# The first MoE's gate and value products formed from seven products of quadrants

## What was changed

The first two feature tiles of each batch (the first pair) stay as they are. From the second pair on, two feature tiles by two halves of the 512 inputs form a 2x2 block matrix for the gate (w=0) and one for the values (w=1); the tokens by inputs form the other. Seven products of quadrants or sums of quadrants, each of 6 matmuls of 128x384, and sums of them give the four results. GpSimd makes the four sums of weight quadrants, ScalarE rounds the pieces and VectorE makes their low parts. VectorE also makes the sums of x, once per batch. Products p2, p3 and p7 are added by TensorE onto a product or a sum in the bank; ScalarE copies p1 and p5 out, VectorE adds, and writes c21, c22 and c12 back to banks, where sigmoid and the multiplications read them. The loops over feature tiles are unrolled. Helpers that only count semaphores are left out of the core of the diff here, with the cut of the result rows and of t1, and the loads.

```diff
+UP_PLAIN = 2
+UP_PAIRS = F1 // 2
+UP_ORDER = ["p1", "p6", "p2", "p4", "p5", "p7", "p3"]
+UP_SUMS = ["u2", "u3", "c21", "c22", "c12"]
+UP_TILES = ["c11", "c21", "c22", "c12"]
+UP_BANKS = {"p1": 0, "p2": 0, "c11": 0, "p5": 1, "p3": 1, "c12": 1, "p6": 2, "p7": 2, "c22": 2, "p4": 3, "c21": 3}
...
+        def up_pieces(i, w):
+            if w == 1:
+                return val_hi, val_lo
+            if i == 1:
+                return in_hi0, in_lo0
+            return tuple(x[:, :, :].rearrange("p s n -> p (s n)") for x in (w_hi, w_lo))
+        def up_bank(w, name):
+            return psum[:, 4 * w + UP_BANKS[name], 0:HALF]
...
+            def up_sums(b, i, w):
+                n = up_at(b, i, w)
+                pool.wait_ge(w_in[w], chunk_there(b, 2 * i + w))
+                if n % UP_SPLIT > 0:
+                    pool.wait_ge(uslo_ok, n)
+                elif b > 0:
+                    pool.wait_ge(inlo_ok, 2 * BLOCKS * b)
+                a11, a12, a21, a22 = (w_raw[:, w, m * PIECE:m * PIECE + PIECE] for m in range(4))
+                s1, s2, s3, s4 = (sums[:, m, :] for m in range(4))
+                nc.gpsimd.tensor_tensor(s1, a21, a22, ALU.add).then_inc(usum_ok, 1)
+                nc.gpsimd.tensor_tensor(s3, a11, a21, ALU.subtract).then_inc(usum_ok, 1)
+                pool.wait_ge(usum_ok, 4 * n + 1)
+                nc.gpsimd.tensor_tensor(s2, s1, a11, ALU.subtract).then_inc(usum_ok, 1)
+                pool.wait_ge(usum_ok, 4 * n + 3)
+                nc.gpsimd.tensor_tensor(s4, a12, s2, ALU.subtract).then_inc(usum_ok, 1)
...
+                up_sums(b, 1, 0)
+                for n, src in enumerate((xs[2], xs[0], xs[3])):
+                    x_sum_low(b, n, src)
+                s_lo_row(b, 0, F1 * b + 1, 0)
+                up_sums(b, 1, 1)
+                s_lo_row(b, 1, F1 * b + 2, 1)
+                for i in range(1, UP_PAIRS):
+                    if i > 1:
+                        if b > 0 and i == 5:
+                            pool.wait_ge(stored, 16 * NT * b)
+                        s_lo_pair(b, i - 1)
+                    for w in range(2):
+                        if i + 1 < UP_PAIRS:
+                            up_sums(b, i + 1, w)
+                        else:
+                            cut_w(w_count(b, UP_CHUNKS + w), w)
+                s_lo_pair(b, UP_PAIRS - 1)
...
+            def round_xs(b, n, src, count):
+                act.wait_ge(xs_ok, 8 * b + count)
+                nc.scalar.activation(ut_tile(n)[0], src[:, :, :], ACT.Copy).then_inc(uthi_ok, 1)
...
+            def up_quarters(b, i, w):
+                act.wait_ge(w_in[w], chunk_there(b, 2 * i + w))
+                if b + i > 1:
+                    act.wait_ge(uprod_ok, 7 * (up_at(b, i, w) - 1))
+                nc.scalar.activation(up_pieces(i, w)[0][:, 0:2 * PIECE], w_raw[:, w, 0:2 * PIECE], ACT.Copy)
+                nc.scalar.activation(up_pieces(i, w)[0][:, piece("a22")], w_raw[:, w, 3 * PIECE:4 * PIECE],
+                                     ACT.Copy).then_inc(uphi_ok, 1)
+            def up_round_sums(b, i, w):
+                act.wait_ge(usum_ok, 4 * (up_at(b, i, w) + 1))
+                nc.scalar.activation(up_pieces(i, w)[0][:, 3 * PIECE:7 * PIECE], sums[:, :, :].rearrange("p s n -> p (s n)"),
+                                     ACT.Copy).then_inc(uphi_ok, 1)
+            def up_keep(b, i, w, name):
+                if b + i > 1:
+                    act.wait_ge(ucomb_ok, ucomb_count(b, i, w, "c22") - 10)
+                act.wait_ge(uprod_ok, uprod_count(b, i, w, name))
+                nc.scalar.activation(up_kept[:, w, 0 if name == "p1" else 1, :], up_bank(w, name),
+                                     ACT.Copy).then_inc(ukeep_ok, 1)
+            def sigmoid(b, i, name):
+                if name == "c11":
+                    act.wait_ge(uprod_ok, uprod_count(b, i, 0, "p2"))
+                else:
+                    act.wait_ge(ucomb_ok, ucomb_count(b, i, 0, name))
+                if i > 1:
+                    act.wait_ge(sf_ok, s_count(b, i - 1, name))
+                nc.scalar.activation(of_tile(expg, name), up_bank(0, name), ACT.Sigmoid).then_inc(usig_ok, 1)
+            def s_high_row(b, i, row):
+                s_high(2 * i + row, row, s_count(b, i, "c22" if row else "c12"))
...
+                up_quarters(b, 1, 0)
+                first_sigmoid(b, 0)
+                up_round_sums(b, 1, 0)
+                round_xs(b, 0, xs[2], 7)
+                round_xs(b, 1, xs[0], 6)
+                round_xs(b, 2, xs[3], 8)
+                s_high(0, 0, S_TILES * b + 1)
+                first_sigmoid(b, 1)
+                round_t1(b)
+                s_high(1, 1, S_TILES * b + 2)
+                for i in range(1, UP_PAIRS):
+                    up_quarters(b, i, 1)
+                    up_keep(b, i, 0, "p1")
+                    up_round_sums(b, i, 1)
+                    if i > 1:
+                        s_high_row(b, i - 1, 1)
+                    sigmoid(b, i, "c11")
+                    if i > 1:
+                        s_high_row(b, i - 1, 0)
+                    up_keep(b, i, 0, "p5")
+                    sigmoid(b, i, "c21")
+                    sigmoid(b, i, "c22")
+                    up_keep(b, i, 1, "p1")
+                    sigmoid(b, i, "c12")
+                    if i + 1 < UP_PAIRS:
+                        up_quarters(b, i + 1, 0)
+                        up_round_sums(b, i + 1, 0)
+                    else:
+                        cut_w_hi(0, CHUNKS * b + UP_CHUNKS, up_ok, 4 * b + 2)
+                    up_keep(b, i, 1, "p5")
+                cut_w_hi(0, CHUNKS * b + UP_CHUNKS + 1, up_ok, 4 * b + 4)
+                for row in (1, 0):
+                    s_high_row(b, UP_PAIRS - 1, row)
...
+            def x_sums(b):
+                n = 8 * b
+                for tile, part in zip(xs, ("b12", "b11", "b22", "b21")):
+                    hi, lo = x_quarter(b, part)
+                    nc.vector.tensor_tensor(tile[:, :, :], hi.bitcast(fp32), lo.bitcast(fp32), ALU.add).then_inc(xs_ok, 1)
+                f12, f11, f22, f21 = (x[:, :, :] for x in xs)
+                dve.wait_ge(xs_ok, n + 2)
+                nc.vector.tensor_tensor(f11, f12, f11, ALU.subtract).then_inc(xs_ok, 1)
+                dve.wait_ge(xs_ok, n + 5)
+                nc.vector.tensor_tensor(f12, f22, f12, ALU.subtract).then_inc(xs_ok, 1)
+                dve.wait_ge(xs_ok, n + 6)
+                nc.vector.tensor_tensor(f22, f22, f11, ALU.subtract).then_inc(xs_ok, 1)
+                dve.wait_ge(xs_ok, n + 7)
+                nc.vector.tensor_tensor(f21, f21, f22, ALU.subtract).then_inc(xs_ok, 1)
...
+            def up_quarters_low(b, i, w):
+                dve.wait_ge(uphi_ok, 2 * up_at(b, i, w) + 1)
+                nc.vector.tensor_tensor(up_pieces(i, w)[1][:, 0:2 * PIECE], w_raw[:, w, 0:2 * PIECE],
+                                        up_pieces(i, w)[0][:, 0:2 * PIECE].bitcast(fp32), ALU.subtract)
+                nc.vector.tensor_tensor(up_pieces(i, w)[1][:, piece("a22")], w_raw[:, w, 3 * PIECE:4 * PIECE],
+                                        up_pieces(i, w)[0][:, piece("a22")].bitcast(fp32), ALU.subtract).then_inc(uqlo_ok, 1)
+            def up_sums_low(b, i, w):
+                dve.wait_ge(uphi_ok, 2 * up_at(b, i, w) + 2)
+                nc.vector.tensor_tensor(up_pieces(i, w)[1][:, 3 * PIECE:7 * PIECE], sums[:, :, :].rearrange("p s n -> p (s n)"),
+                                        up_pieces(i, w)[0][:, 3 * PIECE:7 * PIECE].bitcast(fp32), ALU.subtract).then_inc(uslo_ok, 1)
+            def up_sum(b, i, w, name):
+                p1, p5, u2 = (up_kept[:, w, n, :] for n in range(3))
+                last = {"u2": "p6", "u3": "p7", "c21": "p4", "c12": "p3"}
+                if name in last:
+                    dve.wait_ge(uprod_ok, uprod_count(b, i, w, last[name]))
+                if name == "u2":
+                    dve.wait_ge(ukeep_ok, 2 * up_at(b, i, w) + 1)
+                    dst, src, other = u2, up_bank(w, "p6"), p1
+                elif name == "u3":
+                    dst, src, other = p1, up_bank(w, "p7"), p1
+                elif name == "c21":
+                    dve.wait_ge(ucomb_ok, ucomb_count(b, i, w, "u3"))
+                    dst, src, other = up_bank(w, "c21"), up_bank(w, "p4"), p1
+                elif name == "c22":
+                    dve.wait_ge(ukeep_ok, 2 * up_at(b, i, w) + 2)
+                    dve.wait_ge(ucomb_ok, ucomb_count(b, i, w, "u3"))
+                    dst, src, other = up_bank(w, "c22"), p1, p5
+                else:
+                    dve.wait_ge(ucomb_ok, ucomb_count(b, i, w, "u2"))
+                    dst, src, other = up_bank(w, "c12"), up_bank(w, "p3"), u2
+                nc.vector.tensor_tensor(dst, src, other, ALU.add).then_inc(ucomb_ok, 1)
+            def gate(b, i, name):
+                dve.wait_ge(usig_ok, gate_count(b, i, name))
+                tile = of_tile(expg, name)
```

(198 more changed lines are left out.)

63 lines of the change are left out of this document (26 added, 37 removed).

## What the kernel has to compute

```python
def _moe_ref(x, w_gate, w_val, w_out):        # x (1536, 512), w_gate and w_val (512, 1536)
    g = x @ w_gate
    silu = g * (1.0 / (1.0 + np.exp(-g)))
    val = x @ w_val
    return (silu * val @ w_out).astype(np.float32)

def _moe2_ref(x, w_in, w_out, alpha):         # w_in (512, 2048), w_out (2048, 512)
    h = x @ w_in
    g = np.maximum(h, 0.0) + alpha * np.minimum(h, 0.0)
    return (g @ w_out).astype(np.float32)

x = attention(q, k, v, proj)                  # q, k, v (2, 8, 768, 64)
x = _moe_ref(x, w_gate, w_val, w_out)
x = _moe2_ref(x, w_in, w_out, alpha)
```

## Where the time went without the edit

| | before |
|---|---|
| median of three runs | 824.02 us (823.15 to 825.72) |
| the profiled execution: own time, span | 824.2 us, 822.2 us |
| busy: PE (TensorE matmul) | 801.6 us, 97% |
| busy: DVE (VectorE) | 515.3 us, 63% |
| busy: ACT (ScalarE) | 396.4 us, 48% |
| busy: POOL (GpSimd) | 331.9 us, 40% |
| share of the chain that ended last: PE, DVE, ACT | 84%, 7%, 7% |
| granted TensorE clock, mean | 0.998 of full |

### Its profile

The page is one execution under the profiler, slowest core; times in us unless marked ns, Lnnn a source line. Parts: engine busy times, 40 slices in busy tenths (PEclk is TensorE's granted clock), DMA queues, the critical chain, the costliest instruction groups (busy, mean ns, idle before and its releaser), DMA issues.

```text
span 822.2 us, 12724 instructions
## 1 busy us (share of the span) xinstructions
PE 801.6 (97%) x4580; PEld 751.7 (91%) x4580; DVE 515.3 (63%) x910; ACT 396.4 (48%) x740; POOL 331.9 (40%) x262
## 2 busy tenths in 40 slices
PE   6999999999999999999999999999999999999998
PEld 5899999999988999999988888899999999878886
DVE  5999999999996222111499788622222018988864
ACT  3888888888886333232352332233333235432241
POOL 3342443442415455553544332135455535443320
PEclk9999999999999999999999999999999999999999
DMA  7954654563401112112313123042221132113102
GB/s 180 203 133 107 132 135 109 131 135 79 95 1 52 52 55 73 47 56 58 118 31 102 52 70 110 1 144 62 65 62 47 51 108 77 52 60 95 52 27 77
DMA packets 98738, 67.72 MB, mean 82 GB/s; under 512 B 31640, under 2 KB 86936, under 8 KB 98688
## 3 DMA queue, kind: packets, MB, share of 16 engines
q1 hardware_dynamic: 97056, 66.67, 31.0%
q10 hardware_dynamic: 1568, 0.39, 0.2%
q0 software_dynamic: 64, 0.00, 0.0%
HBM read 45.10 MB, written 3.15 MB: 59 GB/s over the span
## 4 chain that ended last, share of the span: by engine, by line
PE 84%; DVE 7%; ACT 7%; issue 1%; DMA 1%; POOL 0%; DVEq 0%; POOLq 0%; ACTq 0%
PE psum L1455 20%; PE psum L1456 20%; PE psum L1457 20%; PE psum L1351 9%; PE psum L1433 6%; ACT prob L757 3%; PE psum L1412 3%; PE psum L1409 3%; ACT pt_hi L731 2%; DVE g_lo L1263 1%; DVE t_lo L1156 1%; DVE in_lo L1206 1%; DVE t L1159 1%; DMA pr_raw<-proj 1%; DVE sf L1253 1%
## 5 line engine op out<-in xcount | busy, mean ns | idle before, releaser
L1455 PE MATMUL psum<-x_hi,w_hi 128*128 128x384 f32 x384 | 128.4, 334 | 0.0
L1457 PE MATMUL psum<-x_hi,w_lo 128*128 128x384 f32 x384 | 128.3, 334 | 0.0
L1456 PE MATMUL psum<-x_lo,w_hi 128*128 128x384 f32 x384 | 128.3, 334 | 0.0
L993 DVE TENSOR_TENSOR pt_lo<-psum,pt_hi 128x384 fp32r<-128x384 f32 x192 | 97.2, 547 | 11.0 <-ACT pt_hi L731 10.0
L731 ACT ACTIVATE pt_hi<-psum 128x384 fp32r<-128x384 f32 x192 | 83.8, 489 | 34.0 <-PE psum L1351 31.1
L757 ACT ACTIVATE prob<-psum,rbias 128x768 f32<-128x768 f32 x96 | 95.8, 998 | 5.2 <-DVE rbias L1008 5.2
L782 ACT ACTIVATE w_hi<-w_raw 128x1024 fp32r<-128x1024 f32 x38 | 40.3, 1062 | 114.2 <-PE psum L1457 114.1
L1000 DVE TENSOR_REDUCE negmax<-psum 128x1 f32<-128x768 f32 x96 | 90.8, 946 | 0.1
L1351 PE MATMUL psum<-ident,prob 128*128 128x128 f32 x576 | 82.7, 280 | 7.4 <-ACT prob L757 7.2
L1142 DVE TENSOR_TENSOR expg<-psum,expg 128x768 f32<-128x768 f32 x24 | 23.0, 958 | 98.6 <-ACT expg L826 98.6
L1351 PEld LDWEIGHTS psum<-ident,prob 128*128 128x128 f32 x576 | 64.0, 141 | 22.0 <-ACT prob L757 17.7
(11 more groups left out here) (152 smaller groups left out, 1846.4 us busy)
## 6 DMA issues: line engine op xcount, KB each, us to landing
w_out_raw<-moe_w_out SPq DMA_DIRECT2D x32, 256.0 KB, 2.9
w_raw<-moe_w_in SPq DMA_DIRECT2D x32, 256.0 KB, 3.6
w_raw<-moe_w_gate SPq DMA_DIRECT2D x24, 256.0 KB, 3.0
w_raw<-moe_w_val SPq DMA_DIRECT2D x24, 256.0 KB, 3.3
w_raw<-moe_w_out SPq DMA_DIRECT2D x32, 192.0 KB, 2.6
ka<-tk_hi SPq DMA_DIRECT2D x30, 192.0 KB
raw_k<-k SPq DMA_DIRECT2D x16, 192.0 KB, 3.5
raw_v<-v SPq DMA_DIRECT2D x8, 384.0 KB, 3.3
```

What stands on the lines that cost most here:

```text
L993: nc.vector.tensor_tensor(pt_lo[part], u.rearrange("p (k n) -> p k n", k=3), pt_hi[part].bitcast(fp32), ALU.subtract).then_inc(lo_ok, 1)
L1455: nc.tensor.matmul(dst, ah, bh, start=first and n == 0, stop=False, skip_group_check=onto)
L1456: nc.tensor.matmul(dst, ah, bl, start=False, stop=False, skip_group_check=onto)
L1457: ins = nc.tensor.matmul(dst, al, bh, start=False, stop=last and n == len(pairs) - 1, skip_group_check=onto)
```

## A guess before measuring

TensorE paced the up stage before; after the change VectorE likely would. Ten pairs save 15 us, sums of x cost perhaps 1 us, sum -14 us: 809.5 us predicted, 803 to 817 in eight cases of ten.

## On the chip

Change in run time: +3.2%.

The changed kernel takes 850.56 us (median of four runs, 849.84 to 851.70) against 823.94 us beside it; the ratio is 1.0321, with a 95% interval of 1.0299 to 1.0343. It is slower by 26.6 us, and the sign of the forecast was wrong.

The account below looks back on a forecast made before the run.

Parts of the forecast that it names:

- the sign of the forecast: Whole kernel: faster by over 0.3% at chance 0.89, within 0.3% at 0.04, slower by over 0.3% at 0.07.
- TensorE's saving of at most 20.8 us: Up stage: five pairs in two batches lose 120 matmuls of 0.173 us, so at most 20.8 us go.
- VectorE needs about 15.1 us a pair and so sets the pace: Up stage: VectorE, not TensorE, likely sets the period; ten pairs at about 15.1 us instead of 16.6 save 15 us.
- The low parts of the weights: VectorE in each pair: low parts of weights and sums take 1.21 + 0.93 + 0.60 = 2.7 us, counted twice.
- 0.60 us for the 128x256 low part: VectorE in each pair: one of three prices that make up the 2.7 us for low parts.
- VectorE's order also holds waits for a sigmoid or a product: Up stage: VectorE can overlap operations, but its order also holds such waits; no separate size given.
- The sums of x cost perhaps 1 us, since they run beside the plain pair: Start of each batch: eight sums run beside the plain first pair's 16.6 us of TensorE, costing perhaps 1 us in waits.
- the 7.7 of the sum: Start of each batch: eight sums of x on VectorE at 0.96 us each, 7.7 us per batch.
- The other side at 838 us, 18 us a pair from hops between engines: Up stage: engine hops add to VectorE's 15.4 us; ten pairs lose 14 us, about 838 us; slower by over 0.3%: 0.07.

## Afterwards

### Why the prediction was wrong

The main cause: the forecast left out one cost and put another at 1 us. In each of the eight later pairs (the pairs of feature tiles behind the first one made of seven products), VectorE stands still for 3.3 us while GpSimd computes the low part of the results (s_lo), and VectorE has no slack to make it up. And at the start of each batch the sums of x hold up VectorE's work on the first feature tile, for which TensorE waits. The saving on TensorE is real, and these two eat it. The changed kernel took 850.6 us; with s_lo set to zero, so that GpSimd reads nothing there, it took 827.9 us, without the sums of x 831.6 us, and without both 808.0 us, 1.95% below the 824.0 us of before. The two parts are worth 22.7 and 19.0 us alone and 42.6 us together. 808.0 us is close to the forecast of 809.5 us, but not by its mechanism: there TensorE sets the pace, while the forecast had VectorE set it.

- *TensorE's saving of at most 20.8 us* was right as a term. A pair made of seven products takes 14.65 us when nothing holds TensorE up (with s_lo set to zero), against 16.6 us before.
- *VectorE needs about 15.1 us a pair and so sets the pace* was the first step that failed. A later pair took 17.7 us on average. VectorE's own work is less than forecast: with s_lo set to zero it was busy 13.4 us of a pair. What was left out is that GpSimd holds it up. The low parts of the weights were put at 2.7 us for the gate and for the values alike. For the gate they took 2.3 us, for the values 5.6 us: while GpSimd computes s_lo (two instructions, 4.3 us), the 128x256 low part took 2.07 us against 0.42, and the 128x1024 one 2.87 against 1.22. VectorE's instruction waits for the whole GpSimd instruction: with s_lo cut in short pieces the two fell to 0.49 and 1.49 us, and beside a GpSimd instruction that only writes (a fill, 0.74 us) they took 0.42 and 1.22 us. The Trainium skill, "SBUF — State Buffer", section "Who interferes with whom", says that a VectorE instruction with two SBUF inputs contends with a GpSimd instruction that reads SBUF, and not with one that only writes it. The traces agree with both halves of that rule: 2.07 us beside the subtraction, 0.42 us beside the fill.

The trace of the kernel before already showed it. The forecast took 0.60 us for the 128x256 low part as a plain price, but that is the mean of five at 0.41 us and one at 1.53 us, which ran beside a subtraction of GpSimd's (two views):
```profile
430.65 1.53 DVE L1200 TENSOR_TENSOR in_lo<-w_raw,in_hi 128x256 fp32r<-128x256 f32 x1
...
444.79 0.41 DVE L1200 TENSOR_TENSOR in_lo<-w_raw,in_hi 128x256 fp32r<-128x256 f32 x1
```
```profile
428.88 3.02 POOL L674 TENSOR_TENSOR w_lo<-w_out_raw,w_hi 128x512 fp32r<-128x512 f32 x2 [5.48 <-ACT w_hi L899]
```

- *VectorE's order also holds waits for a sigmoid or a product* named a danger, with no price in the sum. The delay reached TensorE through ScalarE's queue: the copy of the values' first product stood behind two sigmoids that wait for VectorE, and TensorE lost 2.0 us a pair at the next product in that bank. With only that copy moved ahead the kernel took 834.3 us and a later pair 15.5 us, 1.8 us less than most; in that run s_lo fell beside one of the two low parts only, so VectorE was held up 1.65 us less. So the order decided how much of the blocking was paid. That it costs anything without the blocking is not shown: with s_lo set to zero and the order untouched, a pair took 14.65 us.
- *The sums of x cost perhaps 1 us, since they run beside the plain pair* (a batch's first pair, which the change leaves alone) was the second step that failed, and it cost nearly as much. With the sums left out the time fell by 19.0 us. They were compared with TensorE's 16.6 us, not placed in VectorE's order: in the first batch they can start only at 268.3 us, when x's last low part is made, 4.7 us after TensorE began the stage, and the first tile's multiplications stand behind them (9.6 us, not the 7.7 of the sum) and behind the low parts of the next weights (5.6 us, of which 3.2 held up by GpSimd). TensorE waited 6.7 us in the first batch and 2.9 us in the second. Behind these waits 40 matmuls started about 0.32 us apart in place of 0.173, which cost 6.4 us more, and two waits for a copy of ScalarE's were 1.2 us longer each. These make 18.4 of the 19.0 us.
- How much of these 19.0 us is GpSimd holding VectorE up stays open. With GpSimd's reading for the low parts of the sums of x taken out, the time fell by 6.7 us, of which only about 3.5 lie in the first two pairs of the batches. But the sums of x were held up as well: beside GpSimd's sums of weights the first four took 1.49 us each in place of 0.95, and all eight took 11.5 us in the second batch. No run took that away, and none moved the first tile's multiplications ahead of the sums.
- *The other side at 838 us, 18 us a pair from hops between engines* had the later pairs nearly right (17.7 us), by luck, since the blocking was the reason; and it missed what the start of a batch costs.

### What to carry to other kernels

When work moves to VectorE and GpSimd, lay the two timelines side by side and price each instruction with two SBUF inputs by what it takes beside a reading GpSimd, not by its mean; a mean over several may hide the one that was held up. Cutting GpSimd's instruction shorter only helps if GpSimd has time for the overhead. Put a copy that TensorE waits for ahead of operations that wait for a late engine in the same queue. One-off preparation belongs in the sum at its place in its engine's order, from the moment its inputs exist, and not as a total beside another engine's busy time.

### What the runs showed of the hardware that was not expected

TensorE's clock fell to its lower level (1.2 of 2.4 GHz) behind short waits. In the changed kernel, which waited from 278.4 to 285.1 us, the granted clock was 0.54 from 280 to 290 us, and matmuls started 0.32 us apart in place of 0.173. With the low parts of the sums of x set to zero the wait was 3.5 us, and the clock 0.51 from 280 to 290 us. In one of the four later pairs of the first batch of the changed kernel it was 0.83 from 330 to 340 us, where the waits were 0.5 and 1.75 us; in the other three, with waits of 0.25 to 0.5 and of 1.73 to 1.75 us, it stayed at 1.00. What decides between them is not shown here. With the sums of x left out it stayed at 1.00 from 270 to 300 us, beside one wait of 1.2 us.

Cutting a GpSimd subtraction of 128x768 into six of 128x128 made two rows take 6.43 us in place of 4.31.
